# A fused attention and two feed-forward layers: another order of work in the first microseconds

**Trace summary.** The page is one execution under the profiler, slowest core; times in us unless marked ns, Lnnn a source line. Parts: engine busy times, 40 slices in busy tenths (PEclk is TensorE's granted clock), DMA queues, the critical chain, the costliest instruction groups (busy, mean ns, idle before and its releaser), DMA issues.

```text
span 864.5 us, 15925 instructions
## 1 busy us (share of the span) xinstructions
PE 830.9 (96%) x5996; PEld 789.9 (91%) x5996; DVE 638.2 (74%) x954; ACT 532.3 (62%) x1106; POOL 66.9 (8%) x84
## 2 busy tenths in 40 slices
PE   5999898999999999999999989999999999999998
PEld 4888797999998999999999879898899999999998
DVE  5999888788866588835697978887645788445873
ACT  6999976665758664556754556465545545445542
POOL 5566510000000000000000000000000000000000
PEclk8999999999999999999999999999999999999999
DMA  8777936988747677656778379887766766566974
GB/s 195 174 195 190 233 117 233 359 304 292 280 139 298 254 270 259 241 196 236 271 280 317 137 281 369 287 306 261 263 241 256 288 246 242 198 234 247 349 272 152
DMA packets 67845, 215.31 MB, mean 249 GB/s; under 512 B 6240, under 2 KB 19392, under 8 KB 56512
## 3 DMA queue, kind: packets, MB, share of 16 engines
q1 hardware_dynamic: 67776, 214.38, 71.5%
HBM read 150.91 MB, written 63.44 MB: 248 GB/s over the span
## 4 chain that ended last, share of the span: by engine, by line
PE 57%; DMA 5%; DVE 4%; ACT 2%; issue 2%; SPq 0%; DVEq 0%; ACTq 0%
PE ps_u L904 19%; PE ps_d L993 14%; PE ps_d L977 10%; PE ps_y L941 8%; PE ps_h L904 6%; DMA ring<-wi_kept 5%; DVE gr L1805 1%; DVE graw L1758 0%; DVE hsum L1799 0%; DVE xsum L1702 0%; ACT hsum L1277 0%; ACT hsum L1284 0%; DVE graw L1752 0%; DVE wc L1639 0%; DVE xsum L1824 0%
## 5 line engine op out<-in xcount | busy, mean ns | idle before, releaser
L904 PE MATMUL ps_u<-xs_hi,ring 128*128 128x384 f32 x896 | 236.2, 339 | 3.9 <-DMA ring<-wi_kept 2.8
L904 PEld LDWEIGHTS ps_u<-xs_hi,ring 128*128 128x128 f32 x896 | 162.8, 188 | 8.7 <-DMA ring<-wi_kept 4.5
L904 PE MATMUL ps_u<-xs_lo,ring 128*128 128x384 f32 x448 | 151.0, 337 | 0.0
L904 PE MATMUL ps_h<-xs_hi,wc 128*128 128x384 f32 x392 | 116.6, 345 | 8.1 <-ACT hsum L1258 5.3
L993 PE MATMUL ps_d<-ring,gr 128*128 128x256 f32 x1008 | 122.4, 283 | 0.0
L993 PEld LDWEIGHTS ps_d<-ring,gr 128*128 128x128 f32 x1008 | 121.9, 192 | 0.3
L977 PE MATMUL ps_d<-gr,ring 128*128 128x384 f32 x672 | 118.7, 335 | 1.8 <-DVE gr L1805 1.8
L977 PEld LDWEIGHTS ps_d<-gr,ring 128*128 128x128 f32 x672 | 116.7, 188 | 2.5 <-DVE gr L1805 2.5
L1752 DVE TENSOR_TENSOR graw<-graw,ps_u 128x384 f32<-128x384 f32 x90 | 49.5, 553 | 74.8 <-PE ps_u L904 74.8
L1326 ACT ACTIVATE gr<-hsum 128x768 fp32r<-128x768 f32 x64 | 53.3, 844 | 57.8 <-PE ps_d L993 22.4
L904 PEld LDWEIGHTS ps_h<-xs_hi,wc 128*128 128x128 f32 x392 | 73.4, 190 | 13.3 <-issue 6.2
(11 more groups left out here) (132 smaller groups left out, 1412.6 us busy)
## 6 DMA issues: line engine op xcount, KB each, us to landing
ring<-wo_kept SPq DMA_DIRECT2D x56, 1024.0 KB, 4.9
ring<-wi_kept SPq DMA_DIRECT2D x30, 1024.0 KB, 6.8
ring<-wi_kept SPq DMA_DIRECT2D x30, 768.0 KB, 4.4
wo_kept<-wt SPq DMA_DIRECT2D x16, 1024.0 KB, 6.2
wi_kept<-wc SPq DMA_DIRECT2D x14, 1024.0 KB, 5.2
wi_kept<-wc SPq DMA_DIRECT2D x14, 768.0 KB, 6.8
i_stage<-in_w_in SPq DMA_DIRECT2D x18, 512.0 KB, 7.3
o_stage<-in_w_out SPq DMA_DIRECT2D x16, 512.0 KB, 4.3
```

The lines of the kernel that those rows point to most:

```text
L904: mm = pe.matmul(o, w[a][:, c * P:(c + 1) * P], xs[x][:, X_SLOT[k], c, :], start=(k in FRESH and c == 0 and q == 0), stop=(c == 1 and q == ...
```

**Timings so far.**

| | before |
|---|---|
| median of 3 runs | 864.63 us (863.86 to 865.15) |
| profiled execution: its own time | 866.31 us |
| span of the profiled execution | 864.5 us |
| PE busy, share of the span | 830.9 us, 96% |
| DVE busy | 638.2 us, 74% |
| ACT busy | 532.3 us, 62% |
| mean granted TensorE clock | 0.994 |

**Reference program.**

```python
def sm_attn(qq, kk, vv):
    s = scale * qq @ kk.T;  s -= max(s);  a = exp(s);  a /= a.sum() + 1e-9;  return a @ vv
out_up    = repeat(sm_attn(pool4(q), pool4(k), pool4(v)), 4)
out_local = softmax(where(|i - j| < 4, scale * q @ k.T, -1e9)) @ v
x = (out_up + out_local) as (2304, 512)
x = elu(x @ w_in0) @ w_out0                 # (512 -> 2048 -> 512)
out = (s * relu(x @ w_in1)**2 + b) @ w_out1
```

**Patch.** The two halves of q of the first pair are issued from ScalarE's queue, as the first thing in its program; k stays on SyncE's. The scores of the first pair signal after five tiles and again after nine; VectorE scales, masks and takes maxima of five tiles and then of four; ScalarE takes the exponentials in the same two parts; VectorE divides in two parts. TensorE makes 22 products of the 128x128 identity with itself ahead of the first scores and 20 more after the scores of the second pair; nobody reads what they write. GpSimd's pooling of the third pair's queries waits until the first pair's probabilities are divided.

```diff
@@ sync
-            load_qk(0, 0)
+            sp.dma_start(kall[:, 0, :], k_t[0, 0:2]...).then_inc(k_loaded[0], 16)
             load_qk(0, 1)
@@ pool
             pool.wait_ge(dscores_ready, 1)
+            pool.wait_ge(probs_ready, 2)
             pool_q(0, 2)
@@ tensor
+            def idle_turns(count):
+                for _ in range(count):
+                    pe.matmul(ps_x[:, 0, 0:P], ident[:], ident[:], start=True, stop=True)
 ...
+                    if halves and t == NTA - 1:
+                        mm.then_inc(half_scores, 1)
                 mm.then_inc(scores_ready, 1)
 ...
+            pe.wait_ge(consts_ready, 1)
+            idle_turns(22)
             pe.wait_ge(pads_zero, 2)
-            scores(0, 0)
+            scores(0, 0, True)
             dscores(0, 0)
             pe.wait_ge(masked, 1)
             pe.wait_ge(slots_zero, 2 * (CH - 1))
             scores(0, 1)
-            pe.wait_ge(consts_ready, 1)
+            idle_turns(20)
@@ scalar
+            for h in range(2):
+                act.dma_start(qbd[h * D:(h + 1) * D, 0, h, :], q_t[0, h]).then_inc(q_loaded[0], 16)
             act.sem_inc(turn_copied, E_CREDIT)
 ...
-            exp_band(0, 0, range(NT))
+            act.wait_ge(half_negmax, 1)
+            for t in first_tiles:
+                x = prob[:, 0, t, :]
+                ins = act.activation(x, x, ACT.Exp, bias=stat[:, 0, 1, t:t + 1], accum_out=stat[:, 0, 2, t:t + 1])
+            ins.then_inc(half_exp, 1)
+            exp_band(0, 0, last_tiles)
             exp_pooled(0, 0)
             exp_band(0, 1, first_tiles)
@@ vector
+            def first_mask_and_max():
+                for bank, (a, z) in enumerate(((0, NTA), (NTA, NT))):
+                    ready, done, found = ((half_scores, half_masked, half_negmax),
+                                          (scores_ready, masked, negmax_ready))[bank]
+                    dve.wait_ge(ready, 1)
+                    dve.scalar_tensor_tensor(out=prob[:, 0, a:z, :], in0=ps_s[:, bank, ...], scalar=SCALE,
+                                             in1=band[:, a:z, :], op0=ALU.mult, op1=ALU.add).then_inc(done, 1)
+                    dve.wait_ge(done, 1)
+                    dve.tensor_reduce(stat[:, 0, 1, a:z], prob[:, 0, a:z], AX_X, ALU.max, negate=True).then_inc(found, 1)
+            def first_normalise():
+                dve.wait_ge(half_exp, 1)
+                d = divisors(0, 0, P, 0, NTA, 0, half_recip)
+                x = prob[:, 0, 0:NTA]
+                dve.tensor_tensor(x, x, d.broadcast_to([P, NTA, WIN]), ALU.mult)
+                normalise_band(0, 0, NTA)
 ...
-            mask(0, 0)
-            max_band(0, 0)
+            first_mask_and_max()
             pool_k(0, 1)
             max_pooled(0, 0)
             mask(0, 1)
             max_band(0, 1)
-            normalise_band(0, 0)
+            first_normalise()
             normalise_pooled(0, 0)
```

More of the change, by code:

```diff
@@ L180, in attention_moe_moe2 @@
         masked = sem("masked")
+        half_scores = sem("half_scores")
+        half_masked = sem("half_masked")
+        half_negmax = sem("half_negmax")
+        half_exp = sem("half_exp")
+        half_recip = sem("half_recip")
         negmax_ready = sem("negmax_ready")
@@ L555, in load_down @@
                              ).then_inc(ring_loaded[n % RING], 16)
-            load_qk(0, 0)
+            sp.dma_start(kall[:, 0, :], k_t[0, 0:2].rearrange("h d s -> (h d) s")).then_inc(k_loaded[0], 16)
             load_qk(0, 1)
@@ L746, in _, with scores @@
         def _(pe):
-            def scores(n, u):
+            def idle_turns(count):
+                for _ in range(count):
+                    pe.matmul(ps_x[:, 0, 0:P], ident[:], ident[:], start=True, stop=True)
+            def scores(n, u, halves=False):
                 pe.wait_ge(k_loaded[u], 16 * (n + 1))
@@ L1541, in max_pooled, with divisors @@
                                   -SCALE / POOL ** 2, None, ALU.mult).then_inc(negmax_ready, 1)
-            def divisors(n, u, rows, a, z, done):
+            def divisors(n, u, rows, a, z, done, part=None):
+                step_done = part or recip_ready
                 x = stat[0:rows, u % 2, 3, a:z]
                 sums = stat[0:rows, u % 2, 0:3:2, a:z].rearrange("p k t -> p t k")
[L1547 to L1550, removed]
+                dve.tensor_reduce(x, sums, AX_X, ALU.add).then_inc(step_done, 1)
+                dve.wait_ge(step_done, done + 1)
+                dve.reciprocal(x, x).then_inc(step_done, 1)
+                dve.wait_ge(step_done, done + 2)
@@ L1551, in divisors, with normalise_band @@
                 return x.unsqueeze(2)
-            def normalise_band(n, u):
+            def normalise_band(n, u, first=0):
                 i = n * CH + u
                 dve.wait_ge(exp_ready, 2 * i + 1)
-                d = divisors(n, u, P, 0, NT, 4 * i)
-                x = prob[:, u]
-                dve.tensor_tensor(x, x, d.broadcast_to([P, NT, WIN]), ALU.mult).then_inc(probs_ready, 1)
+                d = divisors(n, u, P, first, NT, 4 * i)
+                x = prob[:, u, first:NT]
+                dve.tensor_tensor(x, x, d.broadcast_to([P, NT - first, WIN]), ALU.mult).then_inc(probs_ready, 1)
@@ new lines, in first_mask_and_max @@
+            def first_mask_and_max():
[3 more added lines that the diff above has]
+                    dve.wait_ge(ready, 1)
+                    dve.scalar_tensor_tensor(out=prob[:, 0, a:z, :],
+                                             in0=ps_s[:, bank, 0:(z - a) * WIN].rearrange("p (t w) -> p t w", w=WIN),
+                                             scalar=SCALE, in1=band[:, a:z, :], op0=ALU.mult, op1=ALU.add).then_inc(done, 1)
+                    dve.wait_ge(done, 1)
+                    dve.tensor_reduce(stat[:, 0, 1, a:z], prob[:, 0, a:z], AX_X, ALU.max, negate=True).then_inc(found, 1)
```

**Outcome.** The kernel needs nearly the same time, 0.47% more.

| | before | after |
|---|---|---|
| median of 22 executions each, taken side by side | 865.73 us (863.86 to 869.01) | 875.54 us (863.48 to 884.10) |
| ratio, after to before | | 1.0047 (95% interval 1.0027 to 1.0067) |
| profiled execution: its own time | 866.31 us | 865.94 us |
| span of the profiled execution | 864.5 us | 863.9 us |
| PE busy | 830.9 us, 96% | 841.9 us, 97% |

The kernel became slower. The ratio and its interval leave out executions more than 1.5% above the fastest one, ten of the 22 after; the median has them all. Of the 22 executions after, 15 took longer than the longest of before (869.01 us), 13 of them 874 to 879 us, and 7 took 863.5 to 867.8 us. The profiled execution is one of those 7.

The account below looks back on a forecast made before the run. The prediction took ScalarE to bound the loop, so only its shift at the loop's entry counted. Gains from earlier q, split and clock, eaten by the identity products, summed to -0.2 us: 864.4 us, range 862.6 to 866.0.

Parts of the forecast that it names:

- ScalarE sets the pace: In the loop, ScalarE was taken as the limit, busy 35.00 of 35 us from 25 to 60 us.
- everything later should shift by as much: After the loop's entry, all was to move as much as ScalarE's copy there, at 21.10 us before, forecast 20.6 to 21.5.
- What the earlier q, the split and the clock give: In the opening: no late q, five tiles first, fast products; first scores to first exponential 1.8 us instead of 4.24.
- The price of the identity products at the full clock: In the opening, each 128-column identity product on TensorE was to take about 0.22 to 0.25 us when fast.
- The fillers: The 22 and 20 identity products in the opening, claimed to eat the gains of earlier q, split and clock.
- the sum is near zero, -0.2 us: Whole kernel: gains in the opening and the cost of the identity products nearly cancel, leaving -0.2 us.
- The strongest way to the other side: In the opening, cheaper products or an earlier clock rise start scores near 5.5 us: 861.9 us; faster by over 0.2% had 0.22.

**Why the prediction was wrong.**

The forecast was 864.4 us, no change, with a range of 862.6 to 866.0 us. Measured was 875.54 us in the median, 9.8 us more than before, and a ratio of 1.0047 (1.0027 to 1.0067) when the longest executions are left out.

**The main cause: q of the first pair on ScalarE's queue, at work beside SyncE's.** With those two loads moved and nothing else changed, the kernel took 877.3 us against 865.2 us of the kernel before. With the whole change but q back on SyncE's queue it took 865.9 us against 865.8. The two loads need not even be moved: added on ScalarE's queue to the old kernel, into a tile nobody reads, they made it 877.6 us; added on SyncE's queue, 866.1 us against 864.3. With q on ScalarE's queue but SyncE's loads held until it had landed, the time was 865.8 us against 864.3. So what makes the loss is two loads on ScalarE's queue in the first microseconds, while SyncE's queue loads too. It is not the order of SyncE's loads, which the added loads left as it was, and the moved loads added no bytes.

Over all runs, 35 of 46 executions of the four kernels with both queues at work together took longer than 869 us. Of the others it was 5 of 133, and one of these was the kernel before itself, with 877.95 us. The second queue makes frequent what is rare without it.

That the queues have to be at work at the same moment, and that added bytes alone do little, is less sure: the kernel that held SyncE's loads and the one with the added loads on SyncE's queue ran on another chip, on which no kernel with the long times was run.

How it reaches the time is seen in an execution of 877.2 us with q alone moved. Four of the 16 parts of a load of k landed 3.4 us ahead of the other twelve at 15 us, and the spread grew to 8.5 us. Loads of q and k from 60 to 95 us landed 11 us after their issue instead of 4.2, and the DMA engines were busy all the time while they moved 174 GB/s instead of 198. TensorE waited 11.0 us for q in the loop. The pace of the loop passed from ScalarE to the loads, and at the end of the attention the kernel was about 11 us late.

The parts came apart in the short executions too. In three of 865.5 to 867.2 us with both queues at work (the whole change, the change without the products, the kernel with the added loads), the twelve parts of the same load came 1.9 to 2.2 us behind the four; in the five traces without that, 0.4 to 0.9 us. In those three the spread, 4.0 to 4.4 us at that load, was down to 1.3 to 1.8 us by 70 us. So the gap opened in all four traces with both queues at work; it closed in the three short executions and grew in the long one. What decides that is not shown.

The split of four and twelve fits what the Trainium skill states in "DMA: Bandwidth & Descriptors", section "Why a DMA increments its semaphore by 16 and not by 1": a load goes to the largest number of DMA engines, at most 16, that divides the slowest dimension of both sides. By that rule v's load of 72 rows runs on twelve, and they carry more than the other four. The trace agrees in its four early and twelve late signals, though these do not name their engines.

Three things stay open. Why packets take longer once the parts are apart (186 ns for 2,304 bytes instead of 143) is not shown. Nor is why some executions escape: 7 of 22 with the whole change took 863.5 to 867.8 us. The mean granted clock doesn't tell: it was 0.998 in one of 871.5 us and 0.990 in one of 866.7 us. And no long execution of the whole change itself was traced; that they have the same cause rests on the same two moved loads and on the loss going with them.

Point by point:

- "ScalarE sets the pace", so "everything later should shift by as much" as its copy at the entry of the loop: this step failed. It held in the profiled execution after, where the loop shifted by 0.09 to 0.13 us up to 95 us. It does not hold where the loads set the pace: with q alone moved the copy was 0.82 us late, and the end of the attention about 11 us. It failed at the end of the attention as well, on one queue: with the identity products alone ScalarE ran 1.1 us ahead up to 92 us and began the first layer 2.1 us late, in an execution of 866.8 us. The row that gave ScalarE 35.00 of 35 us also had a DMA share of 0.74, and from 60 to 95 us it was 0.80: the loads came close behind. The prediction took the new queue as an earlier landing and nothing else; what it does to the loads behind it had no term in the sum.
- "What the earlier q, the split and the clock give": q was not earlier. It had landed by 6.36 us after and 6.35 us before. Why it need not be, the Trainium skill states in "DMA: Bandwidth & Descriptors", section "Rules for kernel authors": spreading loads over issuing engines does not add bandwidth, as all run on the same 16 DMA engines; the two landings agree. The split, with the later pooling, does give: without the identity products ScalarE entered the loop 2.4 us sooner.
- The price of the identity products at the full clock was right: 20 of them took 4.73 us, 0.237 us each, where 0.22 to 0.25 was forecast. The row it came from gives more, 0.28 us (three products of 144 columns in 0.95 us). That the 22 ended at 9.02 us, near the forecast 8.8, is in part luck: 11 of them ran slow, at 0.43 us each, where 8 or 9 at 0.45 to 0.5 us were forecast. With the products alone only 7 ran slow, and the first scores began at 8.11 us.
- The fillers, as the prediction calls the identity products, eat what the rest gives, and "the sum is near zero, -0.2 us": this was right for the opening (ScalarE's third copy at 20.99 us, forecast 20.6 to 21.5), and for the whole change without the second queue: 865.9 against 865.8 us, a ratio of 1.0006 (0.9988 to 1.0024).
- The strongest way to the other side, cheaper products and 861.9 us, did not come. The way that came, slower by the loads, had 0.14 and no mechanism.

**What to carry to other kernels.**

A loop that one engine paces with the DMA engines 75 to 80% busy is close to being paced by its loads. Before loads are moved or put on another queue, look at the DMA share and at the time from issue to landing inside the loop, and not only at when the moved load lands. Take several executions: the one trace of this change showed a kernel as fast as the old one, while 15 of 22 were slower than the slowest of before.

**What the runs showed of the hardware that was not expected.**

In the execution of 877.2 us, two loads of 144 KB on a second queue, landed by about 7 us, left the first queue's loads slower for the next 100 us. No load was issued on the second queue after them.

A gain at the opening was not kept as such. Without the identity products, but with q on ScalarE's queue, the loop ran 2.4 us ahead up to 92 us and stood 0.2 to 0.3 us behind by the first layer, in an execution of 867.2 us. With the identity products alone, on one queue, it ran 1.1 us ahead and then stood 2.1 us behind. In both, TensorE waited longer for the q of the last pair than in the kernel before, where it was 0.94 us. First without the products, then with the products alone:

```profile
96.93 1.33 PE L759 MATMUL ps_s<-kall,qbd 128*64 128x70 f32 x36 [2.33 <-DMA qbd<-in_qt]
...
97.56 1.33 PE L758 MATMUL ps_s<-kall,qbd 128*64 128x70 f32 x36 [1.70 <-DMA qbd<-in_qt]
```

These waits took 1.3 and 0.7 us of the lead. The rest went behind them, where the granted clock fell in both, to 0.66 and 0.70 from 105 to 110 us; how much of it the clock took is not shown.

In the profiled execution of the whole change the granted clock was lower at the end of the attention (columns as above):

```profile
101.00:113.00 12.00, 11.08 (x108) 9.07 (x103) 8.58 (x19) 11.24 (x43) 6.48 (x4) 0.72 0.54 150
```

It was 1.00 there in the execution of before. Between 97 and 102 us TensorE had paused 0.92 us for ScalarE's copies. The kernel before paused 1.28 and 0.92 us between 103 and 108 us at a clock of 1.00, so this pause alone does not explain the fall. The first layer began 1.1 us late in this execution and the last one ended 0.6 us early, with shorter waits for the weights on the way: 1.6 us instead of 2.8 us in front of the costliest group of products.
